# Clustered attention with two mixers on one core: reordering the opening of the software pipeline

## The chip, the cores and the metric

The kernel runs on one core of a Trainium2 chip. A core has TensorE (PE, matrix products into the PSUM memory), VectorE (DVE), ScalarE (ACT), GpSimd (POOL), which can't read PSUM, and SyncE (SP), which here issues every DMA. They run their own instruction streams and meet through semaphores. The metric is the device time of one execution in microseconds; a smaller one is better.

## The reference

```python
q_n = q / (norm(q) + 1e-6); k_n, c_n likewise            # q, k, v: 2 x 8 heads x 768 x 64; 16 centroids per head
q_assign = argmax(q_n @ c_n.T); k_assign = argmax(k_n @ c_n.T)
mask = q_assign[:, :, :, None] == k_assign[:, :, None, :]
scores = where(mask, q @ k.T / 8, -1e9)
attn = exp(scores - max(scores)); attn = attn / (sum(attn) + 1e-9)
x = (attn @ v) as 2 x 768 x 512
# channel mixer: xk, xr = mixtures of x and x shifted by a token
x = sigmoid(xr @ w_r) * (relu(xk @ w_k) ** 2 @ w_v)
# token mixer, then a second channel mixer
u = x + (relu(x.T @ w_tok1) @ w_tok2).T
out = u + relu(u @ w_ch1) @ w_ch2
```

## The kernel before, in words

Attention is done for 8 pairs of heads (`PAIRS`), then the mixers follow. This case is about the first two pairs, and nearly all about pair 0.

For each pair q, k and v are loaded whole. **Choosing the cluster** of each query and key: `sims` (L883) multiplies q and k by the centroids, 12 calls per pair (6 for q, 6 for k; each call leaves two matmul rows in the trace), `choose` on VectorE (L1259 to L1272) makes a one-hot row from it in five operations, op 1 to op 5. `masks` on TensorE (L893, L895) counts the keys of each cluster and transposes the one-hot rows; ScalarE copies them to `onehot_t` (L666), VectorE writes which clusters have keys into `has_w` (L1281, in `has_keys`). `spread` (L905) multiplies the two, and VectorE sets queries without keys to zero with it (`zero_lonely`, L1289; for pair 0 also L1375, which writes q1 directly). The one-hot rows, scaled by 2^33, are written as extra rows into the operands of the score matmul: keys by ScalarE (L674), queries by GpSimd (L523, in `query_masks`, after a `clear_row` at L509).

**High and low parts**: operands are held as two reduced-precision floats. q1 and k1 hold the high parts, q2 and k2 high and low ones. For pair 0 they are made in place by ScalarE and GpSimd (`first_key_low` L486, `first_query_low` L493). From pair 1 on GpSimd makes kl (L541) and ql (L556), ScalarE or GpSimd kh and qh, and SyncE copies them by DMA to their rows (`place_first`, `place`). Only when every first part of pair 0 is done does SyncE load pair 2 into the freed buffers (`placed(1)`, then `next_qk(0, 0)`).

**Maxima first**: `rough` (L927) makes a first product, 24 units per pair of 128 queries by 384 keys; VectorE reduces each (`half_maximum`, L1294), `maximum` (L1301) folds twelve of them, and TensorE transposes that (`max_rows`, L934), for ScalarE to write as another row of q1 (L683).

**Scores, exponential, values**: a pair is 12 slots of 128 keys, six for each head. In slot n TensorE makes the scores of slot n+1 (L951 and L952, two halves of 384 queries), ScalarE their exponential (L693 and L694, or L696), and TensorE multiplies the exponentials of slot n-1 by v (`values`). For even slots the product has three passes with split operands (L968 to L970), for which GpSimd makes `plo` (L582, the low part of the exponentials) and `vlo` (L575, `value_parts`); for odd slots one full-precision matmul does it (L975). Between these, at five sites of a slot (`between(0)` to `between(4)`), TensorE puts rough units and the sims of the pair after next.

Before step(0) there is an opening without this overlap: on TensorE sims of pairs 0 and 1, masks of pair 0, spreads, 12 rough units of pair 0, max_rows, scores of slot 0. `warm` (L1039) are matmuls whose result nobody reads. No scheduler is at work: the written order of each engine's block is the order of its queue, and tables (`CHOOSE_AT`, `UNIT_SITES`, `sims_slot`) place work in slots.

Of the kernel before, what the change touches and what calls it, by code (L numbers as in the profile page):

```python
# [41 lines left out]
KC = S // P  # L42
# [28 lines left out]
def build(nc, q_t, k_t, v, centroids, mu_k, mu_r, w_k, w_v, w_r, w_tok1, w_tok2, w_ch1, w_ch2, out_t):  # L71
# [111 lines left out]
    ps_v = bank("ps_v", 2)  # L183
# [41 lines left out]
    for t in range(4):  # L225
        n = NF1 // 4
# [6 lines left out]
    for t in range(4):  # L233
        n = NF2 // 4
# [50 lines left out]

    def sims_slot(p):

        return 1 if isinstance(p, int) and p == 0 else 0

    def whole_probs(n, cut):  # L290

# [151 lines left out]
    def _(pool):  # L443
# [32 lines left out]
        def first_parts():  # L476

            pool.wait_ge(qk_in[0], 32)
            for h in range(2):
                rows = slice(h * D, (h + 1) * D)  # L480
                high(k1[0][h][rows, :], kraw[0][rows, :]).then_inc(k1_in[h], 16)
                pool.drain()
            def first_key_low(h):
                rows = slice(h * D, (h + 1) * D)
                pool.wait_ge(k1_in[h], 16)
                pool.tensor_tensor(k2[0][h][rows, :], kraw[0][rows, :], f32(k1[0][h][rows, :]),  # L486
                                   ALU.subtract).then_inc(second_in[h], 16)
                pool.drain()

            def first_query_low(h):  # L490
                rows, other = slice(h * D, (h + 1) * D), slice((1 - h) * D, (2 - h) * D)
                pool.wait_ge(q1_in[h], 16)
                pool.tensor_tensor(q2[0][h][other, :], qraw[0][rows, :], f32(q1[0][h][rows, :]),  # L493
                                   ALU.subtract).then_inc(second_in[h], 16)
                pool.drain()

            clear_row(0)
            pool.wait_ge(onehot_step, 5)
            first_key_low(0)
            query_masks(0, 0)  # L500
            pool.wait_ge(q_zeroed, 2)
            first_query_low(0)
            first_key_low(1)
            first_query_low(1)
            for done in (kl_done, qh_done, ql_done):
                pool.sem_inc(done, 1)
# [5 lines left out]
        def query_masks(q, i):  # L512

            if not (isinstance(q, int) and q < 2):
                pool.wait_ge(scores_ready, GIVEN + 2 * SLOTS * (q - 1))
                pool.sem_inc(parts_begun, 1)
            if not (isinstance(q, int) and q == 0):
                clear_row(i)
            pool.wait_ge(onehot_t_ready, q + 1)
            pool.sem_inc(parts_begun, 1)  # L520
            for h in range(2):
                g = QG[h]
                pool.tensor_scalar(q1[i][h][MASK1[h]:MASK1[h] + G, :], onehot_t[g:g + G, :], BIG, -BIG,  # L523
                                   ALU.mult, ALU.add).then_inc(parts_pool, 1)
                pool.drain()
# [94 lines left out]
                pool.tensor_tensor(lo, staged(n, lo), f32(hi), ALU.subtract).then_inc(w_lo_pool, 1)  # L620

        first_parts()
        value_parts(0, 0, 0)
        step(0, 1, 0, True, True)
        step(1, 0, 1, True)
# [250 lines left out]
    def _(pe):  # L876
# [104 lines left out]
        def step(p, i, place, back, front, cut):  # L981


            q = p + 1
            similarities = [(x, t) for x in range(2) for t in range(KC)] if front else []
            for n in range(SLOTS):
                units = units_of(p, n, back)
                sites = UNIT_SITES[len(units)]

                def between(site):  # L990
                    if site in sites:
                        ahead, m = units.pop(0)
                        rough(p + ahead, (i, 1 - i)[ahead], m)
                    for _ in range(2 if n == 0 else 1):
                        if similarities and n >= sims_slot(p):
                            sims(q + 1, i, place + 1, *similarities.pop(0))

                if n == 4:
                    if front:
                        pe.wait_ge(onehot_step, 5 * (q + 1) + 2)  # L1000
                    max_rows(p, 1)
                if n == 10 and back:
                    if front:
                        pe.wait_ge(q_zeroed, 2 * (q + 1) + 2)
                    max_rows(q, 0)
                between(0)
                for half in range(2):
                    if n < SLOTS - 1:
                        scores(p, i, n + 1, half)
                    elif back:  # L1010
                        scores(q, 1 - i, 0, half)
                    between(1 + half)
                if front and n == KC - 1:
                    masks(q + 1)
                if front and n == 8:
                    spread(q + 1, 1)
                if isinstance(p, int) and p == 0 and n == 0:
                    for half in range(2):
                        spread(1, half, ps_v[:, half, :])
                if isinstance(p, int) and p == 0 and n == 1:  # L1020
                    pe.wait_ge(q_zeroed, 4)
                for half in range(2):
                    if n > 0:
                        values(p, i, n - 1, place, half, cut)
                    elif not (isinstance(p, int) and p == 0):
                        values(p - 1, 1 - i, SLOTS - 1, place, half, True)
                    between(3 + half)
                if front and n == 7:
                    spread(q + 1, 0)
            if not back:  # L1030
                for half in range(2):
                    values(p, i, SLOTS - 1, place, half, cut)
# [3 lines left out]
        def warm(times):  # L1036

            for _ in range(times):
                pe.matmul(ps_s[:, 2, 0:HALF].rearrange("p (a b) -> p a b", a=3), onesb[:, :],  # L1039
                          onesb[:, :].unsqueeze(1).to_broadcast([P, 3, P]), start=True, stop=True)  # L1040
# [4 lines left out]
        pe.wait_ge(setup_pool, 5)  # L1045
        pe.wait_ge(cen_sq, 2)
        pe.transpose(side[:, 0:P], cen[:, :, :].rearrange("p a d -> p (a d)"), ident[:, :]).then_inc(cen_t, 1)
        warm(4)
        pe.wait_ge(cblk_ready, 2)

        for x in range(2):
            for t in range(KC):
                sims(0, 0, 0, x, t)
        for x in range(2):
            for t in range(KC):
                sims(1, 1, 0, x, t, ps_v[:, 0, :])
        masks(0)
        warm(2)
        spread(0, 0)
        spread(0, 1, ps_v[:, 1, :])  # L1060
        warm(3)
        for n in range(2 * KC):
            rough(0, 0, n)
            warm(1)
# [1 line left out]
        warm(5)  # L1066
        scores(0, 0, 0, 0)
        scores(0, 0, 0, 1)
        pe.wait_ge(q_zeroed, 2)
        masks(1)  # L1070
        step(0, 0, 0, True, True, True)
        step(1, 1, 0, True, True, True)
        with pe.Fori(1, PAIRS // 2 - 1) as it:
# [138 lines left out]
    def _(dve):  # L1212
# [78 lines left out]
        def half_maximum(q, n):  # L1291

            dve.wait_ge(rough_ready, UNITS * q + n + 1)
            dve.tensor_reduce(halfmax[:, n // 2, n % 2:n % 2 + 1], rough_bank(q, n), AX.X,  # L1294
                              ALU.max).then_inc(halfmax_ready, 1)
# [41 lines left out]
        def step(p, i, last_divide, back, front):  # L1337

            q, r = p + 1, p + 2

            def between(n, u):

                if last_divide and (n, u) in DIVIDE_AT:
                    divide(p - 1, 1 - i, DIVIDE_AT.index((n, u)))
                if front and (n, u) in CHOOSE_AT[sims_slot(p)]:
                    op = CHOOSE_AT[sims_slot(p)].index((n, u)) + 1
                    choose(r, op, op)
                if front and (n, u) == (5, 2):
                    has_keys(r)
                if front and (n, u) in ZERO_AT:  # L1350
                    zero_lonely(r, i, ZERO_AT.index((n, u)))

            for n in range(SLOTS):
                units = units_of(p, n, back)
                for u, (ahead, m) in enumerate(units):
                    half_maximum(p + ahead, m)
                    if (ahead, m) == (0, UNITS - 1):
                        maximum(p, 1)
                    if (ahead, m) == (1, 2 * KC - 1):
                        maximum(q, 0)  # L1360
                    between(n, u)
                for u in range(len(units), 3):
                    between(n, u)
                if isinstance(p, int) and p == 0 and n == 0:
                    zero_lonely(1, 1, 0, ps_v[:, 0, :])
                    zero_lonely(1, 1, 1, ps_v[:, 1, :])

        DIVIDE_AT = ((2, 0), (4, 1), (7, 0), (9, 0), (10, 0), (11, 2))
        CHOOSE_AT = (((1, 2), (2, 0), (3, 0), (3, 1), (3, 2)), ((2, 2), (3, 0), (3, 1), (3, 2), (4, 0)))
        ZERO_AT = ((7, 2), (8, 2))  # L1370
        def first_query_high(half, bank):

# [14 lines left out]
                zero_lonely(0, 0, 1, ps_v[:, 1, :])  # L1387
        maximum(0, 0)
        choose(1, 2, 5, ps_v[:, 0, :])
        has_keys(1)  # L1390
        dve.wait_ge(mu_in, 32)
        dve.tensor_scalar(omu[:, :, :], mu[:, :, :], -1.0, 1.0, ALU.mult, ALU.add).then_inc(omu_done, 1)
        step(0, 0, False, True, True)
# [155 lines left out]
```

## Time and profile before

| | us |
|---|---|
| median of 3 runs | 702.11 |
| the runs | 701.67, 702.11, 708.86 |
| the profiled execution | 707.74 |
| its span, first to last instruction | 706.0 |

| engine | busy us | share of the span | instructions |
|---|---|---|---|
| PE | 685.3 | 97% | 3765 |
| DVE | 373.4 | 53% | 661 |
| ACT | 302.4 | 43% | 637 |
| POOL | 213.1 | 30% | 177 |

A share is an average over the whole span. Of TensorE's idle time some ten microseconds lie in the first 55 us, where the pipeline fills. The granted TensorE clock averages 0.981 of full speed over the span, and the places where it is lower are all in the first 58 us. The profiled execution took longer than two of the three runs.

### The profile page before, as it was taken

How to read it: one execution, taken by the hardware profiler on the slowest of the kernel's cores; microseconds unless marked ns; L12 is line 12 of the kernel's file. 1: busy time of each engine (PE TensorE's matmuls, PEld its weight loads, DVE VectorE, ACT ScalarE, POOL GpSimd, SP SyncE). 2: the span in 40 equal slices, each digit the busy share in tenths (PEclk: the TensorE clock that was granted, in tenths of full speed). 3: DMA queues.
4: the chain of work that ended last, by engine and by line, in shares of the span. 5: the costliest groups of instructions: out<-in, count | busy, mean ns of one | idle time of the engine just before them, and what ended most of it. 6: DMA issues, size and time to landing. Idle time of an engine off the chain costs nothing.

```text
span 706.0 us, 10916 instructions
## 1 busy us (share of the span) xinstructions
PE 685.3 (97%) x3765; PEld 630.2 (89%) x3765; DVE 373.4 (53%) x661; ACT 302.4 (43%) x637; POOL 213.1 (30%) x177
## 2 busy tenths in 40 slices
PE   9789999999999999999999999999999999999998
PEld 6477888888888887789999999988999999999998
DVE  4746587778778877975762534457321230230210
ACT  2535777676777776873361524211120120120210
POOL 7654766656665749100000000249000000000000
PEclk7879999999999999999999999999999999999999
DMA  7250717162542603030000000252000000000000
GB/s 227 71 154 1 176 27 202 29 173 72 130 107 50 146 12 120 30 123 28 0 0 0 0 0 1 89 181 89 1 1 24 22 0 33 11 0 33 11 11 33
DMA packets 29953, 42.69 MB, mean 60 GB/s; under 512 B 15328, under 2 KB 18144, under 8 KB 29920
## 3 DMA queue, kind: packets, MB, share of 16 engines
q1 hardware_dynamic: 29920, 42.28, 21.1%
q8 instruction: 17, 0.28, 0.2%
q14 instruction: 16, 0.13, 0.1%
HBM read 22.61 MB, written 3.15 MB: 36 GB/s over the span
## 4 chain that ended last, share of the span: by engine, by line
PE 82%; DVE 7%; issue 4%; POOLq 2%; ACT 2%; DMA 2%; POOL 1%; DVEq 0%; SPq 0%; ACTq 0%
PE ps_s L1081 8%; PE ps_s L1082 8%; PE ps_s L1083 8%; PE ps_v L1082 8%; PE ps_v L1081 8%; PE ps_v L1083 8%; PE ps_v L975 8%; PE ps_s L951 4%; PE ps_x L927 4%; PE ps_s L952 4%; PE ps_s L883 2%; DVE halfmax L1294 2%; PE ps_v L968 2%; PE ps_x L1081 2%; PE ps_x L1083 2%
## 5 line engine op out<-in xcount | busy, mean ns | idle before, releaser
L1294 DVE TENSOR_REDUCE halfmax<-ps_x 128x1 f32<-128x384 f32 x186 | 101.4, 553 | 59.9 <-PE ps_x L927 58.3
L582 POOL TENSOR_TENSOR plo<-whole,phi 128x768 fp32r<-128x768 f32 x42 | 76.6, 1824 | 70.0 <-ACT phi L694 69.0
L927 PE MATMUL ps_x<-k,q 128*128 128x384 f32 (+1 forms) x186 | 91.2, 493 | 4.1 <-DVE halfmax L1294 3.1
L859 ACT ACTIVATE h2h<-ps_s 128x384 fp32r<-128x384 f32 x48 | 23.6, 492 | 155.4 <-PE ps_s L1083 155.4
L975 PE MATMUL ps_v<-probs,vones 128*128 128x384 f32 x200 | 82.8, 501 | 0.1
L951 PE MATMUL ps_s<-q,k 128*128 128x384 f32 x192 | 71.3, 372 | 0.0
L1490 DVE SCALAR_TENSOR_TENSOR h2l<-ps_s,h2h 128x384 fp32r<-128x384 f32 x48 | 26.8, 557 | 74.6 <-ACT h2h L859 74.6
L952 PE MATMUL ps_s<-q,k 97*128 97x384 f32 (+1 forms) x192 | 65.8, 343 | 0.0
L1083 PE MATMUL ps_v<-h2h,c2l 128*128 128x384 f32 x192 | 64.2, 334 | 0.0
L1082 PE MATMUL ps_s<-ul,c1h 128*128 128x384 f32 x192 | 64.2, 334 | 0.0
L1082 PE MATMUL ps_v<-h2l,c2h 128*128 128x384 f32 x192 | 64.2, 334 | 0.0
L1081 PE MATMUL ps_s<-uh,c1h 128*128 128x384 f32 x192 | 64.2, 334 | 0.0
L1081 PE MATMUL ps_v<-h2h,c2h 128*128 128x384 f32 x192 | 64.2, 334 | 0.0
L1083 PE MATMUL ps_s<-uh,c1l 128*128 128x384 f32 x192 | 64.2, 334 | 0.0
L693 ACT ACTIVATE whole<-ps_s 128x384 f32<-128x384 f32 x84 | 41.6, 496 | 36.6 <-PE ps_s L952 36.0
L927 PEld LDWEIGHTS ps_x<-k,q 128*128 128x128 f32 (+1 forms) x186 | 36.5, 197 | 20.2 <-DVE halfmax L1294 8.0
L696 ACT ACTIVATE probs<-ps_s 128x384 f32<-128x384 f32 x100 | 44.6, 496 | 21.6 <-PE ps_s L952 20.9
L1497 DVE TENSOR_TENSOR result<-xt,ps_v 128x384 f32<-128x384 f32 x16 | 8.9, 555 | 82.9 <-PE ps_v L1083 82.9
L453 POOL TENSOR_SCALAR t1h<-stage 128x1536 fp32r<-128x1536 f32 x1 | 1.5, 1487 | 160.9 <-PE ps_x L1083 160.9
L1309 DVE RECIPROCAL sums<-sums 128x128 f32<-128x128 f32 x48 | 45.3, 944 | 0.0
L785 ACT ACTIVATE relu<-ps_s 128x384 f32<-128x384 f32 x32 | 15.8, 492 | 67.6 <-PE ps_s L1083 67.3
L975 PEld LDWEIGHTS ps_v<-probs,vones 128*128 128x128 f32 x200 | 36.8, 196 | 7.6 <-ACT sums L707 0.7
(185 smaller groups left out, 1711.3 us busy)
## 6 DMA issues: line engine op xcount, KB each, us to landing
stage<-in_w_ch SPq DMA_DIRECT2D x8, 768.0 KB, 4.5
k<-kh SPq DMA_DIRECT2D x28, 192.0 KB, 3.3
q<-qh SPq DMA_DIRECT2D x28, 192.0 KB, 3.5
qraw<-in_q_t SPq DMA_DIRECT2D x8, 384.0 KB, 4.5
kraw<-in_k_t SPq DMA_DIRECT2D x8, 384.0 KB, 5.1
vones<-in_v SPq DMA_DIRECT2D x16, 192.0 KB, 4.1
out_t<-result SPq DMA_DIRECT2D x16, 192.0 KB, 1.9
k<-kl SPq DMA_DIRECT2D x14, 192.0 KB, 3.9
```

What stands on the lines that cost most here:

```text
L582: pool.tensor_tensor(plo[k % 2][:, :], whole[k % 2][:, :], f32(phi[k % 2][:, :]), ALU.subtract).then_inc(plo_done, 1)
L693: act.activation(whole[n // 2 % 2][:, cols], score, ACT.Exp, scale=SCALE)
L696: op = act.activation(whole_probs(n, cut)[:, cols], score, ACT.Exp, scale=SCALE)
L927: pe.matmul(rough_bank(q, n), q1[i][h][r, t * P:(t + 1) * P], k1[i][h][r, half * HALF:(half + 1) * HALF], start=True, stop=True).then_inc( ...
L951: pe.matmul(dst, k2[i][h][:, keys], q2[i][h][:, q], start=True, stop=False)
L952: pe.matmul(dst, k1[i][h][r, keys], q1[i][h][r, q], start=False, stop=True).then_inc(scores_ready, 1)
L975: mm = pe.matmul(dst, vones[i][h][:, c, :], whole_probs(n, cut)[:, cols], start=(c == 0), stop=(c == KC - 1))
L1081: pe.matmul(dst, wh, xh, start=first, stop=False)
L1082: pe.matmul(dst, wh, xl, start=False, stop=False)
L1083: return pe.matmul(dst, wl, xh, start=False, stop=last)
L1294: dve.tensor_reduce(halfmax[:, n // 2, n % 2:n % 2 + 1], rough_bank(q, n), AX.X, ALU.max).then_inc(halfmax_ready, 1)
L1309: dve.reciprocal(sums[i][:, cols], sums[i][:, cols]).then_inc(recip_done, 1)
```

## The change

- **TensorE's opening**: of pair 1's twelve sims calls the six for keys no longer stand ahead of pair 0's masks; two come between the masks and the spreads, four behind the spreads. Seven of the warm matmuls go (4 to 2, 2 to none, 3 to none).
- **Pair 1's masks** move from ahead of step(0) into slot 0, behind both halves of the scores of slot 1. VectorE's `has_keys(1)` follows them behind the first reduction of slot 0. In slot 0 the third rough unit stands ahead of the spreads of pair 1.
- **Pair 2's sims** begin in slot 2, two at each site, and no longer in slot 1, one at each site. The five operations of pair 2's choice go to sites (3,0), (3,1), (3,2), (4,0), (4,1); before they stood at (2,2), (3,0), (3,1), (3,2), (4,0).
- **GpSimd**: pair 0's query masks stand ahead of the first `first_key_low`, which no longer waits for pair 0's choice; `value_parts` of pair 0 waits for pair 1's choice (`onehot_step` at 10).

```diff
@@ -285,7 +285,7 @@
     def sims_slot(p):
-        return 1 if isinstance(p, int) and p == 0 else 0
+        return 2 if isinstance(p, int) and p == 0 else 0
@@ -495,9 +495,8 @@
             clear_row(0)
-            pool.wait_ge(onehot_step, 5)
+            query_masks(0, 0)
             first_key_low(0)
-            query_masks(0, 0)
             pool.wait_ge(q_zeroed, 2)
             first_query_low(0)
             first_key_low(1)
@@ -620,6 +619,7 @@
         first_parts()
+        pool.wait_ge(onehot_step, 10)
         value_parts(0, 0, 0)
@@ -985,13 +985,14 @@
                 units = units_of(p, n, back)
-                sites = UNIT_SITES[len(units)]
+                sites = list(UNIT_SITES[len(units)])
                 def between(site):
                     if site in sites:
+                        sites.remove(site)
                         ahead, m = units.pop(0)
                         rough(p + ahead, (i, 1 - i)[ahead], m)
-                    for _ in range(2 if n == 0 else 1):
+                    for _ in range(2 if isinstance(p, int) and p == 0 or n == 0 else 1):
                         if similarities and n >= sims_slot(p):
                             sims(q + 1, i, place + 1, *similarities.pop(0))
@@ -1009,12 +1010,16 @@
+                    if isinstance(p, int) and p == 0 and n == 0 and half == 1:
+                        pe.wait_ge(q_zeroed, 2)
+                        masks(1)
                     between(1 + half)
...
                 if isinstance(p, int) and p == 0 and n == 0:
+                    between(3)
                     for half in range(2):
                         spread(1, half, ps_v[:, half, :])
@@ -1045,20 +1050,21 @@
-        warm(4)
+        warm(2)
         pe.wait_ge(cblk_ready, 2)
         for x in range(2):
             for t in range(KC):
                 sims(0, 0, 0, x, t)
-        for x in range(2):
-            for t in range(KC):
-                sims(1, 1, 0, x, t, ps_v[:, 0, :])
+        for t in range(KC):
+            sims(1, 1, 0, 0, t, ps_v[:, 0, :])
         masks(0)
-        warm(2)
+        for t in range(2):
+            sims(1, 1, 0, 1, t, ps_v[:, 0, :])
         spread(0, 0)
         spread(0, 1, ps_v[:, 1, :])
-        warm(3)
+        for t in range(2, KC):
+            sims(1, 1, 0, 1, t, ps_v[:, 0, :])
@@ -1066,8 +1072,6 @@
         scores(0, 0, 0, 0)
         scores(0, 0, 0, 1)
-        pe.wait_ge(q_zeroed, 2)
-        masks(1)
         step(0, 0, 0, True, True, True)
@@ -1354,6 +1358,8 @@
                     half_maximum(p + ahead, m)
+                    if isinstance(p, int) and p == 0 and (n, u) == (0, 0):
+                        has_keys(1)
@@ -1366,7 +1372,7 @@
-        CHOOSE_AT = (((1, 2), (2, 0), (3, 0), (3, 1), (3, 2)), ((2, 2), (3, 0), (3, 1), (3, 2), (4, 0)))
+        CHOOSE_AT = (((1, 2), (2, 0), (3, 0), (3, 1), (3, 2)), (), ((3, 0), (3, 1), (3, 2), (4, 0), (4, 1)))
@@ -1387,7 +1393,6 @@
         choose(1, 2, 5, ps_v[:, 0, :])
-        has_keys(1)
```

The queue of TensorE from the scores of slot 0 on (q_00 is q1 or q2 of head 0, q_01 of head 1; ps_x is written by rough units, ps_v<-identb is the transpose in masks). Before:

```order
L951 MATMUL ps_s<-q_00,k_00 128x384
L952 MATMUL ps_s<-q_00,k_00 128x384
L893 MATMUL ps_v<-onesb,onehot 128x128 x6
L895 MATMUL ps_v<-identb,onehot 128x128 x6
L927 MATMUL ps_x<-k_01,q_01 128x384
L951 MATMUL ps_s<-q_00,k_00 128x384
L952 MATMUL ps_s<-q_00,k_00 128x384
L951 MATMUL ps_s<-q_00,k_00 128x384
L952 MATMUL ps_s<-q_00,k_00 128x384
L927 MATMUL ps_x<-k_01,q_01 128x384
L905 MATMUL ps_v<-onehot_t,has_w 128x384 x2
L927 MATMUL ps_x<-k_01,q_01 128x384 x2
```

And with the change, the same place:

```order
L951 MATMUL ps_s<-q_00,k_00 128x384
L952 MATMUL ps_s<-q_00,k_00 128x384
L927 MATMUL ps_x<-k_01,q_01 128x384
L951 MATMUL ps_s<-q_00,k_00 128x384
L952 MATMUL ps_s<-q_00,k_00 128x384
L951 MATMUL ps_s<-q_00,k_00 128x384
L952 MATMUL ps_s<-q_00,k_00 128x384
L893 MATMUL ps_v<-onesb,onehot 128x128 x6
L895 MATMUL ps_v<-identb,onehot 128x128 x6
L927 MATMUL ps_x<-k_01,q_01 128x384 x2
L905 MATMUL ps_v<-onehot_t,has_w 128x384 x2
```

Pair 1's masks (L893, L895) now stand behind a rough unit and both halves of the next scores, and two rough units stand between them and the spreads (L905).

The queue of VectorE around slot 3 of pair 0, where pair 2 is chosen (L1301 is the maximum for which max_rows waits). Before:

```order
L1259 TENSOR_REDUCE cmax<-ps_s 128x24
L1294 TENSOR_REDUCE halfmax<-ps_x 128x1
L1263 TENSOR_TENSOR cwin<-ps_s,cmax 128x384
L1294 TENSOR_REDUCE halfmax<-ps_x 128x1
L1265 TENSOR_TENSOR cwin<-cwin,rank 128x384
L1294 TENSOR_REDUCE halfmax<-ps_x 128x1
L1301 TENSOR_REDUCE maxcol<-halfmax 128x2x3
```

With the change (line numbers are 4 higher):

```order
L1263 TENSOR_REDUCE cmax<-ps_s 128x24
L1298 TENSOR_REDUCE halfmax<-ps_x 128x1
L1267 TENSOR_TENSOR cwin<-ps_s,cmax 128x384
L1298 TENSOR_REDUCE halfmax<-ps_x 128x1
L1305 TENSOR_REDUCE maxcol<-halfmax 128x2x3
L1269 TENSOR_TENSOR cwin<-cwin,rank 128x384
```

Op 3 of the choice (cwin times rank) has moved from ahead of the maximum to behind it.

## Rows read from the trace of the kernel before

**Rows 1.** The head of the page: the span.

```profile
span 706.0 us, 10916 instructions
```

**Rows 2.** Stretches: length; busy PE, PEld, DVE, ACT, POOL; granted clock; DMA share, GB/s.

```profile
10.30:23.95 13.65, 12.28 (x52) 8.44 (x52) 7.85 (x17) 3.49 (x5) 8.60 (x11) 0.50 0.42 133
23.95:37.56 13.61, 8.05 (x53) 5.58 (x52) 10.78 (x22) 8.12 (x14) 11.51 (x10) 1.00 0.44 115
37.56:47.80 10.24, 10.24 (x37) 9.58 (x36) 2.79 (x5) 5.25 (x9) 5.56 (x5) 0.50 0.69 166
47.80:54.65 6.85, 4.23 (x25) 3.35 (x24) 4.98 (x8) 1.64 (x4) 2.63 (x2) 1.00 0.26 100
54.65:58.05 3.40, 3.40 (x10) 2.80 (x10) 1.07 (x3) 1.94 (x4) 0.00 (x0) 0.50 0.02 5
```

**Rows 3.** TensorE in order of time: start, length, line, [idle before it <-what ended it].

```profile
11.73 2.75 PE L883 MATMUL ps_v<-cblk,kraw 128*128 128x32 f32 x12
14.29 0.83 PE L893 MATMUL ps_v<-onesb,onehot 128*128 128x128 bf16 x6
...
19.52 0.66 PE L927 MATMUL ps_x<-k,q 80*128 80x384 f32 x1 [1.02 <-POOL q L523]
...
27.77 0.49 PE L934 MATMUL ps_s<-ident,maxcol 128*64 128x128 f32 x3 [1.53 <-DVE maxcol L1301]
...
31.46 0.49 PE L893 MATMUL ps_v<-onesb,onehot 128*128 128x128 bf16 x6 [1.52 <-DVE onehot L1272]
...
36.73 0.41 PE L883 MATMUL ps_s<-cblk,qraw 128*128 128x32 f32 x2 [2.12 <-DMA kraw<-in_k_t]
...
38.95 0.67 PE L968 MATMUL ps_v<-phi,vhi 128*128 128x384 f32 x1
...
49.99 0.34 PE L968 MATMUL ps_v<-phi,vhi 128*128 128x384 f32 x1
...
54.23 0.49 PE L934 MATMUL ps_s<-ident,maxcol 128*64 128x128 f32 x3 [2.62 <-issue]
```

**Rows 4.** VectorE in order of time, same columns.

```profile
11.14 0.56 DVE L1265 TENSOR_TENSOR cwin<-cwin,rank 128x384 f32<-128x384 f32 x1
...
12.32 0.56 DVE L1272 TENSOR_TENSOR onehot<-cwin,cfirst 128x384 bf16<-128x384 f32 x1
...
16.30 0.56 DVE L1259 TENSOR_REDUCE cmax<-ps_v 128x24 f32<-128x384 f32 x1
17.33 0.55 DVE L1375 TENSOR_TENSOR q<-qraw,ps_s 64x384 fp32r<-64x384 f32 x1 [0.47 <-PE ps_s L905]
...
30.75 0.56 DVE L1272 TENSOR_TENSOR onehot<-cwin,cfirst 128x384 bf16<-128x384 f32 x1
...
51.45 2.02 DVE L1265 TENSOR_TENSOR cwin<-cwin,rank 128x384 f32<-128x384 f32 x1
```

**Rows 5.** GpSimd in order of time, same columns.

```profile
15.39 0.73 POOL L509 MEMSET q<- 1x768 f32 x1
...
18.45 0.82 POOL L523 TENSOR_SCALAR q<-onehot_t 32x768 fp32r<-32x768 bf16 x1 [0.27 <-issue]
...
27.90 1.81 POOL L493 TENSOR_TENSOR q<-qraw,q 64x768 fp32r<-64x768 f32 x1 [0.22 <-issue]
30.55 0.97 POOL L453 TENSOR_SCALAR vhi<-vones 128x192 fp32r<-128x192 f32 x2 [0.83 <-issue]
...
33.11 1.81 POOL L582 TENSOR_TENSOR plo<-whole,phi 128x768 fp32r<-128x768 f32 x1 [0.26 <-issue]
...
41.37 1.80 POOL L556 TENSOR_TENSOR ql<-qraw,qh 128x768 fp32r<-128x768 f32 x1 [1.43 <-ACT qh L740]
43.43 1.82 POOL L582 TENSOR_TENSOR plo<-whole,phi 128x768 fp32r<-128x768 f32 x1 [0.25 <-issue]
51.25 1.80 POOL L582 TENSOR_TENSOR plo<-whole,phi 128x768 fp32r<-128x768 f32 x1 [6.00 <-ACT phi L694]
```

**Rows 6.** The chain that ended last: the load of pair 2.

```profile
30.19 6.50 DMA kraw<-in_k_t
```

## The prediction

> **What bounds the kernel now.** I read the page first: the span [rows 1] and TensorE busy for 97% of it. So only two things can be won: the time in which TensorE is idle, and the time in which its clock is low. The stretches [rows 2] tell where these are. TensorE has the granted clock 0.50 (1.2 GHz) in 10.30 to 23.95, 37.56 to 47.80 and 54.65 to 58.05, and 1.00 (2.4 GHz) between them. The timeline of TensorE [rows 3] names its idle times: 1.02 us for GpSimd's mask row, 1.53 for the maximum, 1.52 for pair 1's one-hot rows, 2.12 for pair 2's keys from memory, 2.62 ahead of max_rows at 54.23. The two later falls of the clock follow the 2.12 and the 2.62; the one at 37.56 is the dear one, 10.24 us at half pace for work that fills them all. Then I read who is late: VectorE [rows 4], GpSimd [rows 5] and the load [rows 6].
>
> **The profiled execution is not the median one.** It took 707.74 us, 1.74 more than its span, and the median is 702.11, that is 5.6 less. Half of the low stretch 37.56 to 47.80 is 5.1 us. So I take it that two of the three runs lack this stretch or most of it, and that only the profiled one shows all that the change can remove. The sum below stands against 707.74.
>
> The Trainium skill (TensorE: Matmul & The Clock Gate, Part 1: The HAM clock gate) says that the moment of such a change of level differs from run to run of one kernel, since what watches the activity doesn't start anew with the kernel. No single trace can show that. By that rule, 702.11 and 707.74 are one kernel without and with the fall, and against an execution without it the change would gain 5.6 less than the sum below gives.
>
> **The change, part by part.** "Behind" below means later on the same queue.
>
> *Opening.* Pair 0's choice ends at 12.88 (VectorE's op at 12.32) [rows 4], but TensorE is in the key sims of pair 1 from 11.73 and begins the masks at 14.29 [rows 3]. Without them ahead, masks begin at about 12.8, so all that hangs on pair 0's one-hot rows comes 1.5 earlier. GpSimd's clear ends at 16.12 and its first mask row can follow at 16.4 instead of 18.45 [rows 5]. But this isn't the gain. Four of the six key sims now stand behind the spreads: 12 matmul rows took 2.57 us (11.73 to 14.29), so these 8 take 1.7. The spread released VectorE's product at 17.33, so its end moves to about 15.8; the sims behind it end at about 17.4, and VectorE's cmax of pair 1 (16.30 before) starts only then, ahead of that product, which writes q1 [rows 4]. That product ends at about 18.65, and the first rough unit starts at 18.8 instead of 19.52. **Gain 0.7.** Low bound 0.3 (sims at the pace of a busier queue), high 1.5 (if the clock there were high). The seven warm matmuls lay in waits and cost nothing; that their absence keeps the clock low for longer is a rival.
>
> *Up to pair 1's choice.* Nothing else changes, so max_rows comes at 27.0 (27.77), the choice ends at 30.6 (31.31), pair 0's first parts at 29.0 (29.71), the load of pair 2 lands at 36.0 (6.5 after the issue, [rows 6]; TensorE took its wait off at 36.73).
>
> *Masks into slot 0.* In the 1.52 us of idle before 31.46 TensorE can now make scores of slot 1; the masks follow at about 30.7. That work was waiting behind the masks, so TensorE is ahead by its length. It then waits a microsecond more for the one-hot copy ahead of the spreads, because two rough units stand before them. Neither sets the end: at slot 1's values it meets GpSimd.
>
> *Sims of pair 2 in slot 2.* The 2.12 us wait goes. TensorE reaches the values of slot 1 with nothing of pair 2 ahead of it. It gets to the sims at about 36.2, 0.2 behind the load. If the load is later, the wait for plo in slot 3, below, absorbs up to 2.3.
>
> *GpSimd's chain is late next.* value_parts stood at 30.55 [rows 5] and now waits for the choice at 30.6, so it starts at 30.8. Its two first operations took 0.97 together beside VectorE's op at 30.75, which reads two tensors; apart they may take 0.3 less. The first plo starts at 33.1 again, ends at 34.9, and slot 1's values start at 35.0 instead of 38.95. From plo(0) on the queue is full: plo(0) at 33.11, kl, clear, two mask rows, ql at 41.37 after 1.43 us of waiting for qh, plo(1) from 43.43 to 45.25 [rows 5]. The qh wait goes, since ScalarE's exponentials no longer wait for scores that stood behind the sims. So plo(1) ends at 43.9, and slot 3's values start at 44.1 instead of 49.99 [rows 3]. **Gain 5.9** at this point; the 0.7 of the opening isn't added to it, since the first plo starts when it did. TensorE itself needs less: 38.95 to 49.99 is 11.04, of it 8.85 at the low level, so 6.6 at the high one, and 0.3 for two sims more. It would be there at 41.9 and waits 2.2 us. Bounds: 5.2 (plo(1) 0.7 late, as qh keeps half its wait), 8.1 (no wait at all).
>
> *Choice of pair 2 behind the maximum.* From slot 3's values at 49.99 to max_rows at 54.23 passed 4.24 us. In it op 3 took 2.02 us at 51.45 beside GpSimd's plo at 51.25, while the same op took 0.56 at 11.14 [rows 4, 5]. Now it stands behind the maximum. What must still pass is three matmuls (0.53), the last rough unit until its reduction starts (0.4), the reduction (0.55), the maximum and its way to TensorE (0.35): 1.9. **Gain 2.3.** Bounds 1.5 and 2.6. Op 3 will still meet plo(2), which starts at about 44.2; cover is slot 4, since the one-hot rows are wanted in slot 5 only, some 3.5 us later.
>
> *Clock.* The wait of 2.2 us in slot 3 is like those of 2.12 and 2.62 after which the clock fell. I expect a fall there, for as long as the one at 54.65 (3.40 us). It replaces that one, so the two cancel, except that the matmul stretch of slot 3 and the maximum fall into it: **0.5 lost**.
>
> *Sum:* 5.9 + 2.3 - 0.5 = 7.7, so 707.74 - 7.7 = **700.0 us**. After 58 us TensorE's queue is the same and full, so what is won stays. Against the median shown it is 2.1 us less.
>
> **The rivals.**
> 1. *No fall in slot 3.* The wait is split by where it lies, or is shorter. Then 0.5 isn't lost and the 1.7 us that the stretch 54.65 to 58.05 costs are saved: 697.8. For it: 1.53 and 1.52 us of idle had no fall behind them. Chance 0.25.
> 2. *The fall lasts as long as the one at 37.56.* 10.24 instead of 3.40 us low costs 3.4 more: 703.4, in some or most executions. For it: TensorE was busy in all of that stretch and stayed low. Chance 0.14.
> 3. *The slower side: TensorE stays low from the opening on.* Fewer warm matmuls and a wait of over 1 us ahead of the first rough unit leave it less busy, and the rise at 23.95 doesn't come until the overlap is full. The rough phase then loses 1.1, and slots 0 to 3 run at half pace: slot 3's values at about 49 instead of 44.1, which gives 704.5; ten microseconds more of it in slots 4 to 7 cost 5: 709.6. It turns slower than the median shown from 4.2 us of low clock beyond my forecast's. Against it: the stretch of rough and warm matmuls before 23.95 is untouched. Chance 0.07.
> 4. *More than forecast.* GpSimd's chain isn't the bound, because plo(1) ends earlier or ql takes less. At most all idle time and both low stretches vanish: 1.53 + 1.52 + 2.12 + 2.62 + 5.1 + 1.7 = 14.6, so 693.1; I put it at 695. Chance 0.09.
> 5. *The load of pair 2 lands over 2.3 us late.* It starts as early as the first parts let it, beside pair 1's copies as before. Each microsecond beyond the cover costs one; with one, 701.0. Chance 0.05.
> The forecast has 0.4.
>
> **How the numbers follow.** From 700.0, rivals 1 and 2 set the bulk of the range, with bounds of the terms of 0.7 on either side: 696.5 to 704.0 leaves out most of rivals 3 and 4. About 1% is what a measurement of this kernel can tell from no change, 7 us. Faster by that much is under 695.1: most of rival 4 as well as runs in which the kernel before shows its slow value more often, 0.11. Slower by it is over 709.1: the end of rival 3, 0.03. The rest is within 1%.
>
> **What the profile of the changed kernel would show.** First rough unit at 18.8; max_rows at 27.0; no wait on the load; slot 1's values at 35.0 and released by GpSimd; slot 3's values at 44.1 with a wait of 2 us for plo in front; max_rows of slot 4 at 46.5 with under 1 us of idle; op 3 behind it; one low stretch of some 3.4 us behind 44. Wrong would be: a wait for the load in slot 2 above 1 us, slot 3's values later than 45, or a second low stretch before 60.

## The result

| | before | with the change |
|---|---|---|
| median of 20 runs, us | 702.64 | 699.0 |
| lowest to highest | 700.18 to 708.86 | 697.32 to 703.56 |
| profiled execution, us | 707.74 | 699.16 |
| its span | 706.0 | 697.3 |
| mean granted clock | 0.981 | 0.987 |

The ratio is 0.9937, with a 95% interval of 0.9923 to 0.9951. That is 4.4 us by the ratio and 3.6 by the medians: a clear gain, and below the 1% that the chances were about. The forecast was 700.0, in 696.5 to 704.0. A run over 1.5% above the fastest of its kernel counts as a slow one and is left out below; there is one, 711.56 us, in the changed kernel with its similarities part undone.

The stretches of the changed kernel, with the columns of [rows 2] (length; busy PE, PEld, DVE, ACT, POOL; granted clock; DMA share, GB/s):

```profile
10.60:24.30 13.70, 10.89 (x48) 8.03 (x47) 8.50 (x19) 4.53 (x6) 9.40 (x11) 0.50 0.37 123
24.30:44.85 20.55, 15.94 (x100) 12.60 (x99) 14.38 (x29) 13.80 (x26) 16.25 (x15) 1.00 0.58 154
44.85:48.25 3.40, 3.40 (x13) 2.91 (x12) 2.16 (x5) 1.19 (x3) 2.15 (x2) 0.50 0.68 229
```

The opening is at the low level for as long as before. The long low stretch at 37.56 is gone, and one of 3.40 us begins 0.7 us behind the end of the wait in slot 3, as the forecast had it.

TensorE in order of time (start, length, line, [idle before it <-what ended it]):

```profile
12.87 0.82 PE L893 MATMUL ps_v<-onesb,onehot 128*128 128x128 bf16 x6 [1.47 <-DVE onehot L1276]
...
15.91 1.75 PE L883 MATMUL ps_v<-cblk,kraw 128*128 128x32 f32 x8
18.81 0.66 PE L927 MATMUL ps_x<-k,q 80*128 80x384 f32 x1 [1.15 <-DVE q L1381]
...
27.05 0.49 PE L934 MATMUL ps_s<-ident,maxcol 128*64 128x128 f32 x3 [1.18 <-DVE maxcol L1305]
...
30.84 0.51 PE L893 MATMUL ps_v<-onesb,onehot 128*128 128x128 bf16 x6
...
33.19 0.48 PE L905 MATMUL ps_v<-onehot_t,has_w 128*128 128x384 bf16 x2 [1.10 <-ACT onehot_t L666]
...
35.05 0.41 PE L968 MATMUL ps_v<-phi,vhi 128*128 128x384 f32 x1 [0.34 <-POOL plo L581]
...
36.53 0.53 PE L883 MATMUL ps_s<-cblk,qraw 128*128 128x32 f32 x4
...
44.14 0.44 PE L968 MATMUL ps_v<-phi,vhi 128*128 128x384 f32 x1 [1.37 <-POOL plo L581]
...
46.16 0.82 PE L934 MATMUL ps_s<-ident,maxcol 128*64 128x128 f32 x3
...
50.67 0.51 PE L893 MATMUL ps_s<-onesb,onehot 128*128 128x128 bf16 x6
```

Against [rows 3]: the first rough unit at 18.81 for 19.52, slot 1's values at 35.05 for 38.95, slot 3's values at 44.14 for 49.99, max_rows of slot 4 at 46.16 for 54.23. No wait for the load is left. VectorE and GpSimd at the same places:

```profile
45.89 0.17 DVE L1305 TENSOR_REDUCE maxcol<-halfmax 128x6 f32<-128x12 f32 x1
45.98 0.61 DVE L1269 TENSOR_TENSOR cwin<-cwin,rank 128x384 f32<-128x384 f32 x1
```

```profile
30.82 0.67 POOL L453 TENSOR_SCALAR vhi<-vones 128x192 fp32r<-128x192 f32 x2 [1.82 <-DVE onehot L1276]
...
33.06 1.84 POOL L581 TENSOR_TENSOR plo<-whole,phi 128x768 fp32r<-128x768 f32 x1 [0.26 <-issue]
...
40.21 1.81 POOL L555 TENSOR_TENSOR ql<-qraw,qh 128x768 fp32r<-128x768 f32 x1 [0.26 <-issue]
42.28 1.81 POOL L581 TENSOR_TENSOR plo<-whole,phi 128x768 fp32r<-128x768 f32 x1 [0.26 <-issue]
44.34 1.83 POOL L581 TENSOR_TENSOR plo<-whole,phi 128x768 fp32r<-128x768 f32 x1 [0.25 <-issue]
```

GpSimd is without a gap from plo(0) to plo(2), and slot 3's values start when plo(1) ends, at 44.09.

### The profile page after: what moved, and what is told of

Its sections match the earlier page's. It is cut to its first block, busy times and chain, and to the rows that moved or that the text cites. A ratio compares the mean times of both kernels' runs of the same rounds, so it can differ in the third digit from the quotient of the medians.

```text
span 697.3 us, 10902 instructions
## 1 busy us (share of the span) xinstructions
PE 678.7 (97%) x3758; PEld 625.1 (90%) x3758; DVE 371.5 (53%) x661; ACT 302.1 (43%) x637; POOL 213.0 (31%) x177
## 4 chain that ended last, share of the span: by engine, by line
PE 82%; DVE 9%; issue 4%; ACT 2%; POOLq 2%; DMA 1%; DVEq 0%; POOL 0%; ACTq 0%
PE ps_s L1085 8%; PE ps_s L1087 8%; PE ps_s L1086 8%; PE ps_v L1087 8%; PE ps_v L1086 8%; PE ps_v L1085 8%; PE ps_v L975 7%; PE ps_s L951 4%; PE ps_x L927 4%; PE ps_s L952 4%; DVE halfmax L1298 2%; PE ps_s L883 2%; PE ps_x L1085 2%; PE ps_x L1087 2%; PE ps_x L1086 2%
## 5 line engine op out<-in xcount | busy, mean ns | idle before, releaser
L927 PE MATMUL ps_x<-k,q 128*128 128x384 f32 (+1 forms) x186 | 89.7, 485 | 4.3 <-DVE halfmax L1298 3.1
L975 PE MATMUL ps_v<-probs,vones 128*128 128x384 f32 x200 | 80.9, 491 | 0.1
L951 PEld LDWEIGHTS ps_s<-q,k 128*128 128x128 f32 x192 | 36.6, 191 | 7.7 <-ACT phi L694 1.8
```

What stands on the lines that cost most here:

```text
L927: pe.matmul(rough_bank(q, n), q1[i][h][r, t * P:(t + 1) * P], k1[i][h][r, half * HALF:(half + 1) * HALF], start=True, stop=True).then_inc( ...
L951: pe.matmul(dst, k2[i][h][:, keys], q2[i][h][:, q], start=True, stop=False)
L975: mm = pe.matmul(dst, vones[i][h][:, c, :], whole_probs(n, cut)[:, cols], start=(c == 0), stop=(c == KC - 1))
```

## The experiments

One profile is one execution, and executions start up to a microsecond apart, so profiles are compared by distances. All positions in this table are from the start of VectorE's first cmax (op 1 of pair 0's choice), in us; "op 3" is how long pair 2's op 3 took, "load wait" how long TensorE stood idle for pair 2's load, and "clock low" where it was low between the opening and 690 us, from the span's start. The same kernel's median differs by up to 1.5 us between groups of runs (changed 699.0 and 697.53, before 702.64 to 703.83), so the ratios, each with the kernel before in the same group, say more than the medians.

| kernel | first rough unit | plo(0) | slot 3's values | max_rows, slot 4 | pair 2's masks | op 3 | load wait | clock low |
|---|---|---|---|---|---|---|---|---|
| before, first profile | 9.57 | 23.16 | 40.04 | 44.28 | 49.49 | 2.02 | 2.12 | 37.5 to 48, 54.5 to 58 |
| before, second | 10.28 | 23.87 | 36.54 | 40.78 | 45.81 | 2.02 | 1.13 | 36 to 39.5, 49.5 to 53, 312 to 316 |
| before, third | 10.49 | 24.06 | 35.11 | 38.92 | 44.13 | 2.03 | 0.62 | 49 to 52.5, 312 to 315 |
| changed, first | 8.92 | 23.17 | 34.25 | 36.27 | 40.78 | 0.61 | none | 45 to 48 |
| changed, second | 8.92 | 23.18 | 34.24 | 36.12 | 39.67 | 1.50 | none | 32 to 36 |
| similarities part only | 10.37 | 23.97 | 35.05 | 36.92 | 40.47 | 1.46 | none | none |
| choice part only | 10.48 | 24.07 | 35.12 | 36.98 | 40.53 | 1.44 | 0.68 | none |
| slot part only | 9.40 | 22.99 | 34.05 | 35.92 | 39.46 | 0.55 | none | 307 to 311 |
| changed, both undone | 8.92 | 23.20 | 34.28 | 37.61 | 42.79 | 2.04 | 0.88 | 47 to 51, 310 to 314 |
| changed, opening undone | 8.13 | 22.37 | 33.44 | 35.32 | 38.87 | 0.75 | none | 307 to 311 |
| changed, no wait for the choice | 8.93 | 22.52 | 33.70 | 35.68 | 39.34 | 1.93 | none | 32 to 36 |
| changed, wait filled | 8.92 | 23.18 | 34.25 | 36.11 | 39.66 | 0.76 | none | 308 to 312 |
| changed, plo(1) first | 8.92 | 23.19 | 32.74 | 34.73 | 38.31 | 0.55 | none | none |
| similarities part, plo(1) first | 10.49 | 24.08 | 34.58 | 36.57 | 40.21 | 1.91 | none | 308 to 312 |

### The similarities part alone, and the change without it

The kernel before with this alone (and the same undone in the changed kernel):

```diff
-        return 1 if isinstance(p, int) and p == 0 else 0
+        return 2 if isinstance(p, int) and p == 0 else 0
-                    for _ in range(2 if n == 0 else 1):
+                    for _ in range(2 if isinstance(p, int) and p == 0 or n == 0 else 1):
-        CHOOSE_AT = (..., ((2, 2), (3, 0), (3, 1), (3, 2), (4, 0)))
+        CHOOSE_AT = (..., (), ((3, 0), (3, 1), (3, 2), (4, 0), (4, 1)))
```

> The kernel before with one part of the change: pair 2's similarities in slot 2, two at a site, and its choice in the new places. Theory A (nearly all of the gain is that the wait for pair 2's load leaves TensorE's path; from then on GpSimd's chain plo(0) to plo(1) sets slot 3's values): slot 1's values at 35.1, slot 3's values at 44.2 instead of 49.99, released by plo(1), max_rows at 46.3, median about 699.5. Theory B (the gain is spread over the parts, masks and opening having a third each): slot 3's values not before 46, median about 701.5.

> The changed kernel with that one part undone: pair 2's similarities in slot 1 again, one at a site, and its choice in the old places. Theory A: TensorE waits for the load in slot 1 until 36.0, 2.3 us, so all but 0.7 of the gain is gone: median 701.5 to 702, with low clock behind the wait in some executions. Theory B: two thirds of the gain stay, median about 700.2, and the wait is under 1 us.

Measured: alone, 698.33 (697.86 to 699.81, 6 runs), ratio 0.9925 (0.9905 to 0.9946), the whole gain as far as the intervals tell. Undone, 703.69 (699.96 to 708.65, 11 runs), ratio 1.0005 (0.998 to 1.0029), none of it. So the gain is in this part, as theory A had it. But A's reason fails on the second kernel: its load wait was 0.88, not 2.3, and slot 3's values came 34.28 behind the first cmax, as with the change. What it lost in this stretch stands behind them: 3.33 us to max_rows for 2.02 (1.88 in the second profile of the change), and 5.18 more to pair 2's masks for 4.51 (3.55). VectorE and GpSimd of the change with this part undone:

```profile
44.38 2.04 DVE L1269 TENSOR_TENSOR cwin<-cwin,rank 128x384 f32<-128x384 f32 x1
46.34 0.55 DVE L1298 TENSOR_REDUCE halfmax<-ps_x 128x1 f32<-128x384 f32 x1
46.92 0.17 DVE L1305 TENSOR_REDUCE maxcol<-halfmax 128x6 f32<-128x12 f32 x1
```

```profile
44.18 1.82 POOL L581 TENSOR_TENSOR plo<-whole,phi 128x768 fp32r<-128x768 f32 x1 [0.37 <-ACT phi L694]
```

Op 3 began 0.2 us behind plo(2) and ended 0.4 us after plo(2) did, 1.5 us late, and the last reduction and the maximum stood behind it.

### Its two halves apart

The kernel before with only the new places of the choice, `(..., ((3, 0), (3, 1), (3, 2), (4, 0), (4, 1)))` for slot 1's list; and with only the first two edits above, the choice at its old places.

> The kernel before with the five operations of pair 2's choice in the new places alone, its similarities still in slot 1. Theory A (the load wait and the low clock behind it are what cost): the load wait in slot 1 stays, the 2.6 us ahead of max_rows in slot 4 shrink to under 1, median 701 to 702, and single executions still reach 706. Theory F (the blocked op 3 is what cost): median 699.

> The kernel before with pair 2's similarities in slot 2, two at a site, and its choice in the old places, so op 3 stands ahead of the maximum. Theory A: as TensorE waits for plo(1) in slot 3 anyway, op 3 has passed before the last reduction and costs nothing: max_rows 2 us behind slot 3's values, median 698 to 699 as with both. Theory F: max_rows over 3 us behind slot 3's values, median 700.5 or more.

Measured: choice only 698.45 (697.97 to 699.78, 6 runs), ratio 0.9926 (0.9909 to 0.9942); slot only 699.35 (698.04 to 700.71, 6 runs), ratio 0.9935 (0.9916 to 0.9954). Each half alone gives about all that both give; the intervals allow a difference of 1 us or two. For the choice half theory F's 699 came, 0.5 above the measured median, and theory A's 701 to 702 did not: the load wait stays, 0.68 in the profile, and slot 3's values are where they are with both halves (35.12 for 35.05), so this wait costs nothing there. For the slot half, the median lies 0.35 above A's range and below F's, and A's 2 us to max_rows came (1.87), but not for A's reason. TensorE waits for plo(1) in the kernel before too (0.28 in its third profile, below), and op 3 is held all the same. Here op 3 stood ahead of the maximum and took 0.55, because it was 0.4 us ahead of plo(2):

```profile
44.52 0.55 DVE L1265 TENSOR_TENSOR cwin<-cwin,rank 128x384 f32<-128x384 f32 x1
```

```profile
44.90 1.85 POOL L582 TENSOR_TENSOR plo<-whole,phi 128x768 fp32r<-128x768 f32 x1 [0.98 <-ACT phi L694]
```

With two similarities at a site they end one site earlier in slot 3, pair 2's cmax comes earlier (42.65 for 43.13 in the third profile of the kernel before, with slot 3's values at 43.97 and 43.99), and op 3 wins the race. Moving it behind the maximum makes the race harmless. Either will do.

### The kernel before, twice more

> The kernel before, for a second profile of it, since either half of the similarities part alone brought 698.5 to 699.4. Theory G (what costs in most executions is op 3 of pair 2's choice, blocked ahead of the maximum by GpSimd's plo(2), and the fall of the clock behind that wait): the load wait is 1 us or less, slot 3's values start 25 us behind the first rough unit as with the change, op 3 takes 2.0, max_rows comes over 3.2 us behind slot 3's values, low clock behind it; 702 to 704. Theory A (the load wait and the low clock behind it cost in most executions): load wait over 1.5, slot 3's values over 27 us behind the first rough unit.

> The kernel before once more, for a third profile. The same expectations as for the second: theory G 25 us and op 3 at 2.0, theory A over 27 us. If the two profiles differ from each other as the first does from either, the cost depends on how the load and the clock fall in an execution, and no one of the two is the usual case.

Measured: 703.53 and 703.45 (8 runs each). TensorE of the third profile:

```profile
35.08 0.41 PE L883 MATMUL ps_s<-cblk,qraw 128*128 128x32 f32 x2 [0.62 <-DMA kraw<-in_k_t]
...
43.99 0.44 PE L968 MATMUL ps_v<-phi,vhi 128*128 128x384 f32 x1 [0.28 <-POOL plo L582]
...
47.80 0.49 PE L934 MATMUL ps_s<-ident,maxcol 128*64 128x128 f32 x3 [2.30 <-issue]
...
53.01 0.51 PE L893 MATMUL ps_s<-onesb,onehot 128*128 128x128 bf16 x6
```

its op 3 and the plo(2) that began 0.2 us ahead of it:

```profile
45.00 2.03 DVE L1265 TENSOR_TENSOR cwin<-cwin,rank 128x384 f32<-128x384 f32 x1
```

```profile
44.81 1.81 POOL L582 TENSOR_TENSOR plo<-whole,phi 128x768 fp32r<-128x768 f32 x1 [0.87 <-ACT phi L694]
```

and its clock, columns as above:

```profile
49.10:52.50 3.40, 3.40 (x9) 2.19 (x8) 1.05 (x3) 1.09 (x3) 0.00 (x0) 0.51 0.00 0
...
311.90:315.20 3.30, 3.30 (x12) 3.30 (x11) 1.18 (x2) 1.40 (x3) 0.00 (x0) 0.50 0.36 142
```

Three profiles differ in the load wait (2.12, 1.13, 0.62) and in slot 3's values (40.04, 36.54, 35.11), and agree in what is behind these: op 3 at 2.02 or 2.03, 3.8 to 4.2 us to max_rows, a fall of the clock behind it, 5.0 to 5.2 more to pair 2's masks. With the change it is 1.9 to 2.0 and 3.5 to 4.5. Theory G holds for what all share; in slot 3's values the third profile is G's (24.6 us behind the first rough unit) and the second lies between the two theories (26.3, load wait 1.13). From the third profile to the changed kernel's second, pair 2's masks come 4.46 us earlier: 0.87 until slot 3's values, 1.93 until max_rows, 1.66 behind it, where the clock no longer falls. That is about the median's gain of 3.6 to 4.4. (These two executions differ by 6.0 us, 703.45 and 697.45, because the first also has the fall at 312, worth half of its 3.30 us.) The first profile adds a long landing and the stretch at 37.5: its masks stand 3.7 and 5.4 us behind those of the other two.

### GpSimd's chain: plo(1) ahead of pair 1's mask rows

```diff
             prob_low(p, 0)
             if first:
                 key_low(q, i)
+                prob_low(p, 1)
             query_masks(q, i)
             if first:
                 query_low(q, i)
-            prob_low(p, 1)
+            else:
+                prob_low(p, 1)
```

> The changed kernel with GpSimd making plo(1) right behind pair 1's kl, ahead of pair 1's mask rows and ql. Theory A (GpSimd's chain is the bound at slot 3's values): they start at 42.6 with no wait in front, max_rows at 44.7, no low clock behind 44, median 696 to 697. Theory C (another bound stands right behind it: mask rows, ql and their copies are late for slot 4, or the choice stalls): TensorE waits over 1 us in slots 4 to 11 and the median stays at 699.

Measured: 696.3 (695.88 to 697.97, 5 runs), ratio 0.99 (0.9877 to 0.9923). Slot 3's values come 1.5 us earlier and wait for nothing:

```profile
41.68 0.33 PE L970 MATMUL ps_v<-phi,vhi 128*128 128x384 f32 x1
...
43.67 0.49 PE L936 MATMUL ps_s<-ident,maxcol 128*64 128x128 f32 x3 [0.59 <-DVE maxcol L1307]
```

The clock doesn't fall in this profile once it is up, from 24.80 to 690:

```profile
24.80:200.00 175.20, 170.28 (x954) 143.94 (x954) 129.64 (x246) 123.49 (x269) 115.78 (x97) 1.00 0.45 116
200.00:690.00 490.00, 484.67 (x2702) 464.23 (x2701) 227.53 (x377) 169.59 (x357) 79.17 (x44) 1.00 0.12 37
```

Theory A, and the lowest median of the study. GpSimd's chain was the bound at slot 3, and plo(1) had only been written late in it; mask rows and ql, now two microseconds later, made nobody wait.

### The wait filled, and the changed kernel again

```diff
+                if isinstance(p, int) and p == 0 and n == 3:
+                    pe.wait_ge(probs_ready, 8)
+                    for _ in range(8):
+                        pe.matmul(ps_s[:, 1, 0:HALF]..., onesb[:, :], ..., start=True, stop=True)
```

> The changed kernel with 8 matmuls that nobody reads (384 columns, 1.4 us) put into TensorE's wait for plo(1) in slot 3. Theory D (the fall of the clock at 44.9 comes from that idle time): slot 3's values still at 44.1, no low stretch behind it, median 697.5, and the clock mean 0.990 or more in nearly all executions. Theory E (the fall has another cause, or its cost is hidden): a low stretch of 3.4 us stays, median 699 as before the filling.

> The changed kernel itself, for a second profile and beside the others on one chip. Median 699. If the clock's changes of level lie elsewhere in this profile than in the first (not at 24.3, 44.9 and 48.2), and the span differs by half the difference of the low time, then the spread of the runs is the clock's.

Measured: filled 698.11 (697.11 to 699.53, 6 runs); the changed kernel 697.53 (697.35 to 699.87, 6 runs), in another group of runs. These times don't tell the two apart. The filled kernel's profile has slot 3's values at the same 34.25, no idle before them, and no fall behind; pair 2's masks stand at 39.66 for 40.78 in the first profile of the change. So the fall in that place costs 1.1. That the filling took it away isn't shown. The changed kernel's second profile has no fall there either: its clock fell at 32, the wait for plo(1) shrank to 0.4, and its masks are at 39.67. And the profile with the old opening (next section) has the same wait unfilled and no fall until 307:

```profile
43.35 0.44 PE L968 MATMUL ps_v<-phi,vhi 128*128 128x384 f32 x1 [1.36 <-POOL plo L581]
```

Also, the filled kernel's clock fell at 308, behind a wait of TensorE for a gate of the first mixer, which all profiles have; the first profile of the change has it without a fall:

```profile
PE ps_x L1085 <- ACT gate L796: 1.9, 1, 1.9
```

The filled profile took 699.53 with that fall. So theory D's picture of slot 3 came, but one profile doesn't tell it from chance, and its mean clock didn't come: 0.990 or more in 4 of the 6 runs, as in 4 of the 6 of the changed kernel beside the second profile.

The spans of the two profiles of the changed kernel differ by 1.6 us, and half the difference of their low time up to 60 us is 1.7 (13.70 + 3.40 low for 10.24 + 3.40). That agreement is luck. The opening that was low for 3.4 us less reached max_rows at the same 17.16 us behind the first cmax. What makes up the 1.6 is the first cmax, 0.8 us earlier in the span, and the 1.1 of the fall in slot 3, less 0.3 behind pair 2's masks.

### The opening and GpSimd's wait

TensorE's opening of the changed kernel as before (all twelve sims of pair 1 ahead of the masks, warm matmuls 4, 2 and 3; GpSimd's mask rows stay ahead); and the changed kernel without `pool.wait_ge(onehot_step, 10)`.

> The changed kernel with TensorE's opening as before (all twelve similarity calls of pair 1 ahead of pair 0's masks, seven warm matmuls more). If the opening's gain is passed on (value parts wait for the choice, which comes with it): from VectorE's first cmax to the first plo 0.3 to 0.7 us more, median 698.0 to 699.0 beside 697.5 to 699.0 of the change. If it is hidden: no difference in that distance. The mask rows already stand ahead on GpSimd, so a part of the opening's gain may stay.

> The changed kernel without GpSimd's wait for pair 1's choice ahead of the value parts. If the wait costs what it seems to (value parts 1.8 us idle before them): value parts start 0.9 earlier, plo(0) and plo(1) up to 0.9 earlier, median 696.5 to 697.5. If the value parts then hold up op 5 of the choice, as GpSimd's operations hold op 3: the choice ends up to 1 us later, masks of pair 1 later, and nothing is won, 698 to 699.

Measured: opening as before 697.92 (696.95 to 699.45, 7 runs), no wait 697.44 (696.98 to 698.58, 6 runs). The medians don't tell these two and the changed kernel apart. The distances do, and against both parts. With the old opening the first rough unit comes 8.13 behind the first cmax, 0.8 **earlier** than with the new one, and everything to pair 2's masks keeps that (38.87 for 39.67). VectorE with the old opening:

```profile
16.29 0.56 DVE L1262 TENSOR_REDUCE cmax<-ps_v 128x24 f32<-128x384 f32 x1
17.32 0.55 DVE L1380 TENSOR_TENSOR q<-qraw,ps_s 64x384 fp32r<-64x384 f32 x1 [0.47 <-PE ps_s L905]
```

and with the new one:

```profile
17.70 0.56 DVE L1263 TENSOR_REDUCE cmax<-ps_v 128x24 f32<-128x384 f32 x1 [2.86 <-PE ps_v L883]
18.17 0.54 DVE L1381 TENSOR_TENSOR q<-qraw,ps_s 64x384 fp32r<-64x384 f32 x1
```

Without the wait for the choice plo(0) starts 22.52 behind the first cmax for 23.17, slot 3's values 33.70 for 34.25. VectorE's op 5 took 0.56 beside vhi as before, so the wait guards nothing here and costs half a microsecond at slot 3's values, of which 0.3 is left at pair 2's masks (39.34 for 39.67 in the second profile of the change).

### The similarities part with plo(1) first

The kernel before with the three edits of the similarities part and the edit of GpSimd's chain.

> The kernel before with the similarities part of the change and plo(1) ahead of pair 1's mask rows, nothing of the change's opening, masks or value parts. If the rest of the change is worth nothing once GpSimd's chain is short, the median is 696.3 as for the full change with plo(1) ahead. If the rest is worth its 0.7 us of opening, and more since the chain no longer hides it: 697.0 to 698.0.

Measured: 698.73 (697.62 to 699.91, 6 runs), ratio 0.9926 (0.9908 to 0.9944): no faster than the similarities part alone, 2.4 above the full change with the same edit, and neither of the two numbers expected. The two ratios' intervals still overlap a little (0.9877 to 0.9923 for the full change); the distances are clearer. Slot 3's values are at 34.58 for 35.05, where the full change with the edit has 32.74. With a first rough unit at 10.49 for 8.92, TensorE itself is late, 1.8 us by slot 3's values, and waits nothing for plo(1) there, so a shorter chain on GpSimd has little to give. The rest of the change and the short chain pay together. The early mask rows are the likely part of that rest, since the delay is nearly all there at the first rough unit (1.6 of the 1.8), but they weren't tried alone with the short chain.

## Why the prediction was right, and where not

- **First rough unit**: 18.8 forecast, 18.81 measured, and by the path forecast: masks at 12.87, cmax at 17.70 (forecast 17.4), and the unit released by the product that writes q1. What the term had wrong is whose gain it is. It stood under TensorE's opening. The undone opening shows that GpSimd's mask rows alone give 1.4 (9.57 to 8.13), and that the sims behind the spreads, which hold up cmax and so that product, take 0.8 back. I had the delay, but didn't set it against the old opening with the new mask rows. The 1.4 compares two executions whose first cmax is at 9.95 and 9.91. In the kernel before GpSimd's first mask row stood at 18.3 to 18.5 from the span's start in all three profiles, though the first cmax was at 9.95, 9.21 and 8.88: its queue was full and didn't follow the load. So the distance of this unit grows there to 10.28 and 10.49 where the load is early.
- **GpSimd's chain**: plo(0) at 33.1 (33.06), plo(1)'s end at 43.9 (44.09), slot 3's values at 44.1 (44.14), idle in front 2.2 (1.37, and 1.7 with the one at slot 1). A gain of 5.9 at this point (5.85, between these two executions; the last item below says what a usual one has of it). That the chain is the bound is shown by plo(1) put first.
- **Choice behind the maximum**: 2.3 forecast, 4.24 to 2.02 is 2.2 measured, most of the 2.02 being at the low clock. Hardly any idle time was left ahead of max_rows, and op 3 passed in slot 4 as said.
- **Clock**: one fall of 3.40 us behind the wait, as forecast. The term was mis-sized: 0.5 lost, measured 0.7 won. It fell 0.7 us behind the start of slot 3's values, so at max_rows 0.1 was lost (2.02 for the 1.88 of the second profile), and only 2.1 of the 3.4 us lay behind max_rows, where the kernel before had all: 4.51 for 5.21 to pair 2's masks. So the terms measured are 5.85 + 2.2 + 0.7 = 8.8, and the profiled executions are 8.6 apart, for the 7.7 of the sum.
- **Rivals 1 and 2**: 8 of the 20 runs are at 697.3 to 697.8, nine at 698.8 to 699.8, two at 700.7 and 700.9, one at 703.56. Rival 1 (no fall in slot 3, 697.8) is an execution of the same kernel: the second profile, 697.45, has none there, but one at 32, and slot 3's values are at 34.24 all the same. Rival 2's time was 703.4; whether the run at 703.56 is its case isn't shown, since no profile has a long stretch. The load (rival 5) made no one wait. Rivals 3 and 4 didn't come.
- **What the median has of it** is the step that failed. I took two runs of three to be the first profile without its low stretch, and so 2.1 us of gain for the median. The two more profiles don't have that stretch in its length, but have another at 312, and the gain is 3.6 to 4.4. The choice and the fall behind it, which I had as the smaller terms, are what the usual execution gains, while of the 5.9 at slot 3 it sees 0.9 to 2.3 (35.11 and 36.54 for 34.25). The Trainium skill (TensorE: Matmul & The Clock Gate, Part 1: The HAM clock gate) says that the moment of a change of level differs from run to run; three profiles of the kernel before agree, with falls at 37.5 and 54.5, at 36 and 49.5, and at 49 behind the opening. I used it to explain one difference of 5.6 us by one stretch, and the two further profiles don't bear that out.

## What to carry over

A profile is one execution: before pricing a wait, take a second one, and see which waits both have. When an operation on VectorE that reads two SBUF tensors stands ahead of one that others wait for, and GpSimd runs long two-tensor operations of its own in the same stretch, put it behind; here a race decided by 0.2 us was worth 1.9 us, and 1.7 more by the clock. VectorE's reductions and its operations with one operand in PSUM took 0.55 beside the same operations of GpSimd. When a chain on a side engine becomes the bound, first look whether its late member is merely written late: plo(1) moved ahead of rows needed only later gave 1.5 us more.

## What was not expected

- Two edits that each give the whole gain and together give no more: each for itself ends the same race.
- The fall of the clock behind a wait isn't bound to its length alone. The wait of 1.37 us ahead of 44.14 had one behind it and the one of 1.36 with the old opening none; the 2.60 and 2.30 us in the second and third profile of the kernel before had one too, while 1.9 us for the gate had one in some profiles and none in others.
- The load of pair 2, 768 KB, took 6.5 us in the first profile of the kernel before and 5.1 with the choice part only (issued at 31.10, TensorE's wait off at 36.20). What makes the difference wasn't tried.
- The same race is lost once more, in the opening, before and with the change: pair 1's op 3 takes 2.02 us (28.12) beside GpSimd's `first_query_low` (27.90), and 2.01 with the change. There GpSimd then stands idle for 1.82 us until that choice is done (30.82). Moving this pair of operations wasn't tried.
- What the old opening, the new mask rows, no wait for the choice and plo(1) first give together wasn't tried.
